# Reordering the seam between the attention stage and the expert MLP in a fused fp32 kernel

## What was changed

The last fold product moves behind the first up products on TensorE, and ScalarE copies it out after it has stored the first item's h. Fold products with an even number from 2 on use PSUM bank 5 in place of bank 1, so that bank 1 is free for `up(0)`. `up(i)` waits for VectorE's turn of the earlier item's halves one at a time. The load of the second expert's second matrix is issued by GpSimd behind the split of its first matrix, no longer ahead of it. The eight padding stores are four on SyncE and four on ScalarE, where they were five and three.

```diff
--- before.py
+++ after.py
@@ -510,7 +510,7 @@
 
         def fold_bank(i):
 
-            return Y_BANK if i < EARLY or i % 2 else PH_BANK
+            return Y_BANK if i < EARLY or i % 2 else A_BANK + 1
 
         def chunk_at(u, i):
             return K * u + i
@@ -673,7 +673,7 @@
             for i in range(EARLY + M3_BUFS, NJ - 1):
                 load_m3_blocks(i)
             sp.wait_ge(fill_ready, 2)
-            for e in range(E - 3):
+            for e in range(E - 4):
                 row = sp.value_load(fill_i[0:1, e:e + 1], min_val=e * CAP, max_val=e * CAP + N)
                 sp.dma_start(xs_d[bass.ds(row, P), :], fill_row).then_inc(filled, 16)
 
@@ -903,7 +903,6 @@
             pool.wait_ge(w_split[1], 1)
             nc.gpsimd.tensor_tensor(w2_ring[1][:, 0], stage[1], w2_ring[0][:, 0].bitcast(fp32), ALU.subtract
                                     ).then_inc(w_split[1], 1)
-            load_next(1, 1)
             pool.wait_ge(fold_done, NJ)
 
             def up_weights(e):
@@ -931,6 +930,7 @@
                     load_next(1, e + 1)
 
             up_weights(1)
+            load_next(1, 1)
             for i in range(2):
                 pool.wait_ge(fold_stored[i], 16 * NJ // 2)
             down_weights(1)
@@ -1211,9 +1211,9 @@
             upper_first(1)
             fold_rows(EARLY + 1, fold_out_late)
             act.wait_ge(fill_ready, 2)
-            for e in range(E - 3, E):
+            for e in range(E - 4, E):
                 fill_rows(e)
-            for i in range(EARLY + 2, NJ - 1):
+            for i in range(EARLY + 2, NJ - 2):
                 fold_rows(i, fold_out_late)
 
             def store_rows(i):
@@ -1268,9 +1268,10 @@
 
             act.wait_ge(table_ready, 1)
             copy_xt(0)
-            fold_rows(NJ - 1, fold_out_late)
+            fold_rows(NJ - 2, fold_out_late)
             copy_xt(1)
             write_h(0)
+            fold_rows(NJ - 1, fold_out_late)
             for i in range(1, NS):
                 if i >= LAG:
                     copy_ht(i - LAG)
@@ -1998,8 +1999,7 @@
                     pe.wait_ge(mo_loaded, 16 if i < EARLY else 32 + 16 * NQ)
                     pe.wait_ge(m3t_copied, 2 * i + 2)
                     if i == EARLY:
-                        pe.wait_ge(turn_done, K * U)
-                        pe.wait_ge(whole_done, K * U)
+                        pe.wait_ge(att_masked, 2 * K * U)
                     elif i == EARLY + 1:
                         pe.wait_ge(x_done, NT)
                     elif i:
@@ -2091,9 +2091,9 @@
                 pr = entry(par, i, 1)
                 pe.wait_ge(xt_lo, i + 1)
                 pe.wait_ge(w_split[0], 2 * (e + 1))
-                if i:
-                    pe.wait_ge(th_done, 2 * i)
                 for half in range(2):
+                    if i:
+                        pe.wait_ge(th_done, 2 * i - 1 + half)
                     for kc in range(KC):
                         for x, y in TERMS:
                             at = kc * F + half * BANK
@@ -2116,9 +2116,10 @@
                                   start=(j == 0 and x + y == 0), stop=(j == FC - 1 and x == 1))
                 last.then_inc(fy_done, 1)
 
-            fold(NJ - 1, m3t_late, mo_late)
             for i in range(NS):
                 up(i)
+                if i == 0:
+                    fold(NJ - 1, m3t_late, mo_late)
                 if i >= LAG:
                     down(i - LAG)
```

## What the kernel has to compute

```python
x = attn(q, k, v, a_re, a_im)        # complex decayed state, (4, 8, 768, 48) -> 3072 rows of 384
# experts: each of 3072 rows goes to its argmax expert of 8
expert_idx = argmax(x @ w_gate); gate_w = softmax(x @ w_gate)[expert_idx]
for e in range(8):
    h = maximum(x[expert_idx == e] @ w1[e], 0)                  # 384 -> 1024, "up"
    x2[expert_idx == e] = gate_w * (h @ w2[e])                  # 1024 -> 384, "down"
# last block, bilinear
out = ((x2 @ m1) * (x2 @ m2)) @ m3 @ m_out                      # m3 @ m_out is folded: 1024 x 384
```

## Baseline

| | us |
|---|---|
| median of three runs | 919.98 |
| lowest, highest | 914.72, 920.76 |
| profiled execution | 915.56 |
| its span in the profile | 913.8 |
| TensorE (PE) matmul busy | 862.5 (94%) |
| VectorE (DVE) busy | 487.9 (53%) |
| GpSimd (POOL) busy | 418.7 (46%) |
| ScalarE (ACT) busy | 406.4 (44%) |

### One profiled run, no edit

How to read it: one execution, slowest core, us unless ns; L and a number is a source line. 1 busy time by engine, 2 the same in 40 slices (tenths; PEclk the granted TensorE clock), 3 DMA queues, 4 the chain that set the end, 5 groups by cost and what they waited for, 6 DMA issues and landing times.

```text
span 913.8 us, 17906 instructions
## 1 busy us (share of the span) xinstructions
PE 862.5 (94%) x6338; PEld 763.1 (84%) x6338; DVE 487.9 (53%) x816; ACT 406.4 (44%) x621; POOL 418.7 (46%) x266
## 2 busy tenths in 40 slices
PE   1879999989999998899999999999999999999997
PEld 1678988978988856799999999888989898888987
DVE  4978898988967453555455545623323141413220
ACT  5879899878865320333223322322223232312221
POOL 7556467576555369875778587430101000010101
PEclk9989999999999999999999999999999999999999
DMA  9814534634368268988988998752202020000000
GB/s 240 161 27 88 114 62 88 140 88 88 89 202 205 78 202 273 317 294 267 277 274 269 326 275 260 235 140 44 61 9 53 18 45 25 1 35 1 35 1 34
DMA packets 209305, 124.29 MB, mean 136 GB/s; under 512 B 168928, under 2 KB 195952, under 8 KB 208960
## 3 DMA queue, kind: packets, MB, share of 16 engines
q1 hardware_dynamic: 185968, 61.49, 29.7%
q0 software_dynamic: 10096, 36.23, 11.8%
q10 hardware_dynamic: 13152, 25.38, 7.6%
HBM read 88.00 MB, written 35.06 MB: 135 GB/s over the span
## 4 chain that ended last, share of the span: by engine, by line
PE 76%; DVE 6%; ACT 6%; POOL 5%; issue 5%; DMA 1%; SPq 0%; ACTq 0%; POOLq 0%; DVEq 0%
PE psum L2129 21%; PE psum L2114 14%; PE psum L2100 13%; PE psum L2152 11%; PE psum L2008 3%; PE psum L1936 3%; PE psum L482 3%; PE psum L1962 2%; PE psum L1954 1%; PE psum L1973 1%; PE psum L1919 1%; POOL arena L795 1%; DMA h_turned<-arena 1%; DVE arena L1338 1%; POOL arena L783 1%
## 5 line engine op out<-in xcount | busy, mean ns | idle before, releaser
L2129 PE MATMUL psum<-x2t,ring 128*128 128x512 f32 x864 | 197.7, 389 | 0.0
L2129 PEld LDWEIGHTS psum<-x2t,ring 128*128 128x128 f32 x864 | 162.0, 188 | 33.3
L961 POOL DMA_INDIRECT out_dram<-arena x24 | 23.2, 966 | 266.6 <-ACT arena L1316 259.7
L2114 PE MATMUL psum<-ring,f_ht 128*128 x744 | 135.0, 336 | 3.1 <-DVE f_ht L1760 2.8
L2114 PEld LDWEIGHTS psum<-ring,f_ht 128*128 128x128 f32 x744 | 130.4, 188 | 6.4 <-issue 4.2
L1815 DVE TENSOR_TENSOR ab_f<-psum,a_sb 128x512 f32<-128x512 f32 x48 | 33.1, 692 | 186.2 <-ACT a_sb L1306 186.1
L2152 PE MATMUL psum<-wfold_half,ab 128*128 128x384 f32 x576 | 101.0, 334 | 0.0
L2152 PEld LDWEIGHTS psum<-wfold_half,ab 128*128 128x128 f32 x576 | 100.2, 188 | 0.5
L1238 ACT ACTIVATE psum<-arena 128x512 f32<-128x512 f32 x62 | 34.8, 593 | 138.5 <-issue 82.6
L821 POOL TENSOR_TENSOR ring<-stage,ring 128x3072 fp32r<-128x3072 f32 x14 | 95.6, 6825 | 1.2
L1306 ACT COPY a_sb<-psum 128x512 f32<-128x512 f32 x48 | 28.1, 587 | 147.2 <-PE psum L2129 138.9
(11 more groups left out here) (190 smaller groups left out, 1487.7 us busy)
## 6 DMA issues: line engine op xcount, KB each, us to landing
stage<-in_moe_w_dram POOLq DMA_DIRECT2D x28, 768.0 KB, 8.0
h_turned<-arena ACTq DMA_DIRECT2D x31, 512.0 KB, 5.3
arena<-h_turned SPq DMA_DIRECT2D x124, 128.0 KB, 5.0
y_dense<-arena ACTq DMA_DIRECT2D x31, 194.0 KB, 5.1
arena<-x_by_expert SPq DMA_DIRECT2D x124, 48.0 KB, 5.1
arena<-in_a_re_dram SPq DMA_DIRECT2D x24, 192.0 KB, 3.9
arena<-in_a_im_dram SPq DMA_DIRECT2D x24, 192.0 KB, 3.8
arena<-in_q_dram SPq DMA_DIRECT2D x24, 192.0 KB, 3.0
```

The source lines that it names most:

```text
L2114: last = mm(psum[:, 5, 0:DM], f_ht[x][:, j, :], w2_ring[y][:, bass.ds(pr, 1), j * DM:(j + 1) * DM].rearrange("p o c -> p (o c)"), start=(j ...
L2129: last = mm(psum[:, bank, :], m_half[m][x][:, kc, j * P:(j + 1) * P], x2t[y][:, kc, :], start=(kc == 0 and x + y == 0), stop=(kc == KC - 1 ...
```

## On the chip

The edit cost 0.52% of the run time.

| | before | after |
|---|---|---|
| median of 20 runs, us | 917.25 | 922.11 |
| lowest to highest, us | 913.72 to 926.85 | 919.32 to 926.41 |
| ratio after / before | | 1.0052, 95% interval 1.0031 to 1.0072 |
| the profiled execution, us | 915.56 | 924.67 |
| its span, us | 913.8 | 922.9 |

The change made the kernel half a per cent slower. TensorE does the same work (862.5 and 862.0 us), so what was lost is nearly all waiting. The two profiled executions lie 9.1 us apart where the medians lie 4.9 us apart, so the profiles show where the time went and the medians how much of it there is.

What follows compares the result with a forecast made beforehand. TensorE was taken to bound the kernel; 1.0 + 1.0 + 1.0 + 2.0 puts it 5 us ahead, less 4.5 us in new waits for GpSimd, a gain near half a microsecond: 918.8 us, range 912.5 to 924.0.

Steps and rivals of the forecast that it cites:

- the way to slower: Second expert's second matrix lands at 378 us or later; item 7's down products start 4 us later, giving about 924 us.
- Its sum: Whole kernel: 5 us won by TensorE minus 4.5 us of new waits, a gain near half a microsecond.
- the fold product's new place: At up(0), raised with the experiments: if main cause, undoing the late load leaves 920 us or more; no chance given.
- when the late load lands: GpSimd's load of the second expert's second matrix: issued about 362 us, landing near 374 us behind another 1.5 MB load.
- the predicted chain: GpSimd after the late load: splits to 384, 395, 415 and 427 us; item 7's weights at 395 and about 427.
- The gain at the front: TensorE up to the first down products: 1.0 + 1.0 + 1.0 + 2.0, so 5 us ahead after them.
- The waits that were to go: TensorE from 340 us: most of about 5.9 us removed, 3.1 at up products, 2.8 at first down products.
- The padding stores: Before up(0): one store moved to ScalarE brings the first item's rows about 1 us sooner, with no new gap.
- GpSimd catches up later: GpSimd after item 7: it catches up since it had slack waits; no size given.

## Afterwards

### Why the prediction was wrong

The prediction gave 918.8 us with a range up to 924.0 and named the late load as the way to slower, at about 924 us. Its sum came to a gain of half a microsecond (918.8 us is 1.2 us below the 919.98 us that it started from; the sum doesn't give the rest). The kernel became slower, 922.11 us against 917.25, ratio 1.0052. The mechanism it described is the one that acted; two terms of its sum had the wrong size, and the first decided the sign.

In what follows, up(i) and down(i) are TensorE's first and second products of item i, a split is GpSimd's cutting of a 1.5 MB weight matrix into high and low parts, fold(7) is the last fold product, and "from the count product" means from TensorE's small count product ahead of the last fold products, which takes out that the attention stage ends at different moments (322.46 us before, 322.99 us after). The second expert starts with item 3, the third with item 7.

**The main cause: the second expert's second matrix is loaded later and behind another load.** GpSimd splits all weights in one fixed order, so a load that lands late holds up every split behind it. With this one edit put into the kernel before, the time rose from 918.26 us (the kernel before, timed again beside the experiments) to 920.72 us (ratio 1.0035, interval 1.0020 to 1.0050). With only this edit taken out of the changed kernel, it was 917.52 us (1.0003, interval 0.9983 to 1.0022). With the two loads issued at the same moment but in the other order, it was 914.60 us (0.9967, interval 0.9945 to 0.9988). The rival, the fold product's new place, is refuted as the main cause: with the product put back and the late load kept, the kernel was still slower, 920.17 us (1.0039, interval 1.0019 to 1.0059).

It may be a lesser one. GpSimd's late chain starts with the split of the second expert's first matrix, which waits for the end of fold(7). From the count product this split began at 29.6 us in the changed kernel and at 27.6 us with fold(7) put back, and down(7) at 110.7 and 108.5 us. The medians lie 1.9 us apart in the same way (922.11 and 920.17 us), but their intervals overlap, so this part is read from the profiles and not shown by the times. The smaller parts of the change (the waits by halves, the PSUM bank, the padding stores) were tried only together.

**The step that failed: when the late load lands.** The prediction put it near 374 us, some 12 us after its issue at 362 us, as if it were little slower than the slowest single load it had seen (10.9 us). It was split from 381.29 us on, after 15.75 us in which GpSimd stood idle. The two loads do not run side by side: in the run with the order swapped, the first of the pair was there for its cast at 372.51 us, 10.1 us after the issue, and in the changed kernel the second at 381.29 us, 18.8 us after it. A pair costs nearly twice one. That term could have been estimated from the profile before: one load at 10.9 us, so a pair at up to 21.8 us, which from 362 us gives about 384 us. From there the predicted chain went on as written, with its lateness: the split of the third expert's first matrix was over at 402.3 us and not 395, that of its second at 433.5 us and not 427. Before, down(7) had started 11.6 us after its split was over (427.49 against 415.9); the split came 17.6 us later, so down(7) had to start some 6 us later, and it did (433.64). TensorE waited 1.55 us for the first split at up(7) and 1.86 us for the second at down(7).

The run with the order swapped shows that the rest of that step was right. There the late load was in time (372.51 us, 374 predicted), the split after next began at 405.98 us (405 predicted), the split for down(7) ran from 417.47 to 427.15 us (417 to 427 predicted), and down(7) started at 427.31 us.

The Trainium skill bears on this: its page "DMA: Bandwidth & Descriptors", section "Two DMAs through the same engine are not ordered", says that within one queue of one DMA engine descriptors start in order, though a later one may complete before an earlier one has written its data. The swap agrees with the order of starting: the same matrix was there 10.1 us after the pair's first issue when it was issued first, and 18.8 us after it when it was issued second.

**The gain at the front was too high: 5 us ahead at down(0) was forecast.** Counted from the count product, down(0) started 369.25 - 322.46 = 46.8 us later before and 366.56 - 322.99 = 43.6 us after, so TensorE was 3.2 us ahead. The waits that were to go did go: three of 1.0 us for h's turn and the one of 2.8 us at down(0), 5.9 us together. Two new ones came, 3.1 us together; the prediction had ruled out the first and missed the second:

- Up(0) waited 1.44 us. The padding stores, four and four, were to bring the first rows 1 us sooner. They did not: the rows' loads were issued 336.20 - 326.95 = 9.25 us after SyncE's first padding store before, and 336.99 - 327.19 = 9.80 us after it with the change. ScalarE's four stores took 4.52 us to issue where its three had taken 2.91 us. The last store of all was still issued sooner, 4.9 us after the first in place of 5.8, but SyncE then waited 2.3 us for a padding store to land, where it had waited 0.5 us; what held that landing back is not shown. Before, fold(7) had covered this time.
- Up(3) waited 1.67 us for the split of the second expert's first matrix. GpSimd may write that place only when all fold products are done, and with fold(7) behind up(0) it began at 352.57 us, not 350.94, and ended behind TensorE's need. A product moved later also moves what waits for its end.

This second term did not set the changed kernel's time: whatever TensorE was ahead, up(7) and down(7) had to wait for their splits, which ended at 402.3 and 433.5 us. It is what the change is worth without the late load.

**What was ahead was given back at the read-back of h.** With the load issued early, TensorE was 3.6 us ahead at down(0) and 0.7 us at down(7) (104.3 us from the count product against 105.0). Down(1) waited 1.70 us for h and a later down product 0.61 us. TensorE wanted item 1's h more than 3 us sooner than before, but this h was stored no sooner: 356.45 - 322.46 = 34.0 us from the count product before, 357.26 - 323.26 = 34.0 us then, since up(1) stands behind fold(7) in both. ScalarE had it back at 51.3 us before and at 50.0 us then. That is how the lead was lost, and the rest of the change, without the late load, is worth nothing that can be measured (1.0003). The DMA share is 0.64 to 1.14 in the windows between 350 and 380 us of all six profiles; whether a freer channel would have brought h in time was not tried.

In the changed kernel, down(2) waited 3.28 us for h, and ran in 6.00 us where the others take 4.35, since the clock had fallen (below). Both loads were in flight then, but that alone does not make this wait: with the order swapped it was 1.09 us, and with the late load as the only edit there was none. The wait and the slower matmuls, 4.9 us together, do not add to the loss either, since up(7) had to wait for its split until 402.3 us in any case.

**What was right:** that TensorE is the bound, that GpSimd's serial splits become the path once its load is late, that item 7 is where it shows, at its up and at its down products, and that GpSimd catches up later (no product behind down(7) waited for a split).

**What stays open.** The swapped order (914.60 us) and the early load (917.52 us) reach down(7) after the same 104.4 and 104.3 us in their profiles, and their intervals just overlap; whether the swap is really better, and by what, was not tried. The swap's gain over the kernel before does not show in the profiles: from the count product to the last projection products they have 568.4 and 568.1 us. In the changed kernel's profile some 3 us more are lost behind item 7 (576.7 us from the count product to the last projection products, 568.1 before; 5.6 of the 8.6 us are there at down(7)); a wait of 0.90 us for h and idle times of 0.26, 0.82 and 0.44 us, for which the profile names no releaser, are part of it. It was an execution above its median, and no run isolates those.

### What to carry to other kernels

A transfer put off to free the channel must be priced with what will then stand in front of it: here two loads back to back from one issuer cost nearly twice one (18.8 us against 10.1), and issuing first the one that the serial consumer wants first was worth 7.5 us by the medians (922.11 to 914.60). Before moving work later, list what waits for its end, and before making an engine early, see whether the transfers that feed its next steps get early as well; here the h of item 1 did not. Follow a serial helper engine split by split to the first consumer: its slack is what is to be spent, and here down(7) had 11.6 us of it (it started at 427.49, its split was over at 415.9), of which a split 17.6 us later left a loss of 6 us.

### What the runs showed of the hardware

A wait of TensorE can cost more than itself. In the changed kernel, after a wait of 3.28 us at 386.61 us, 24 down matmuls took 6.00 us where they take 4.35 us with the clock granted in full. The windows of the changed kernel (us, then busy time and instructions of PE, PEld, DVE, ACT and POOL, the granted clock, the DMA share and GB/s):

```profile
385.00:390.00 5.00, 3.39 (x14) 3.39 (x15) 3.55 (x6) 1.20 (x3) 5.00 (x1) 0.78 0.70 214
390.00:395.00 5.00, 5.00 (x24) 4.53 (x23) 2.29 (x5) 2.16 (x5) 4.70 (x4) 0.88 0.76 241
395.00:400.00 5.00, 5.00 (x28) 4.73 (x27) 2.02 (x4) 0.88 (x2) 4.92 (x2) 1.00 1.04 317
```

The granted clock is 0.78 and 0.88 as a mean of two windows and 1.00 again from 395 us on; of its two levels, 1.2 and 2.4 GHz, the lower was granted for a part of each. It cost 6.00 - 4.35 = 1.65 us. It doesn't follow each wait: with the late load as the only edit, the up products of item 7 ran in 4.39 us after a wait of 3.58 us, while its down products took 6.00 us after one of 2.00 us (clock 0.81 from 430 to 435 us). With the fold product put back, 18 up matmuls took 5.97 us after a wait of 3.85 us, and in the kernel before 24 down matmuls took 4.45 us after one of 2.81 us. So a new wait of 2 to 4 us here may cost some 1.6 us more, and which ones do is not shown.

Loads of 1.5 MB that GpSimd waited for, from issue to cast, beside the traffic of x and h: with no second load issued beside them 8.6 to 13.1 us (10.9 us in the kernel before), issued first of a pair 10.1 us, and issued second of a pair 17.9, 18.8 and 19.1 us in three kernels. In five-microsecond windows between 360 and 400 us the core as a whole moved at most 347 GB/s in the changed kernel (370 to 375 us), and 413 GB/s in the same window with the late load as the only edit.
